# Attention and two gated layers on one core: the order of early DMA issues and pooled sums, and extra identity products in the first two head pairs

### Which function is being tuned?

```python
q_d, k_d, v_d = (t.reshape(B, H, S // 4, 4, D).mean(axis=3) for t in (q, k, v))
out_d = sm_attn(q_d, k_d, v_d)                  # softmax attention on pooled rows
out_up = np.repeat(out_d, 4, axis=2)
scores = np.where(abs(i - j) < 4, scale * q @ k.T, -1e9)
x = out_up + softmax(scores) @ v                # pooled part plus local part
x = x.transpose(0, 2, 1, 3).reshape(B * S, H * D)   # 2304 x 512
y = ((x @ w_a) * (x @ w_b)) @ w_out             # 512 -> 1536 -> 512
h = y @ w_in                                    # 512 -> 1024
solu = h * softmax(h)
out = layer_norm(solu) * g_ln @ w_out2          # 2304 x 512
```

### What was edited?

In the queue, the loads of the first local unit's q and k are issued ahead of the store of batch 0's pooled v, `v_d` is loaded right behind that store, the loads of batch 1's v stand ahead of those of w_out and the second weight block, and the third weight block is issued ahead of the store of batch 1's pooled v. On GpSimd the second half of batch 0's pooled v is summed ahead of `normalise(2)`, and the sums of batch 1's v wait for two normalised pairs in place of four. TensorE gets four groups of three products of the identity with itself, into banks that are written over afterwards.

```diff
@@ SyncE queue
             load_weights(0)
-            load_wo(0)
+            load_unit_q(1, 0)
+            load_unit_k(1, 0)
             store_vd(0, 0)
             store_vd(0, 1)
-            load_unit_q(1, 0)
-            load_unit_k(1, 0)
             load_vd(0)
+            load_raw(1, 2, 0)
+            load_raw(1, 2, 1)
+            load_wo(0)
             load_wo(1)
             load_weights(1)
-            load_raw(1, 2, 0)
-            load_raw(1, 2, 1)
-            load_wo(2)
             load_raw(1, 0, 0)
             load_raw(1, 0, 1)
+            load_wo(2)
+
+            sp.wait_ge(s.x_summed, PPB)
+            load_weights(2)
             store_vd(1, 0)
             store_vd(1, 1)
-
-            sp.wait_ge(s.x_summed, PPB)
-            load_weights(2)
@@ TensorE
+            def keep_busy(dst, count):
+
+                for _ in range(count):
+                    mm(dst[:, 0:128], ident[:, :], ident[:, :], start=True, stop=True)
+
             def head_turn(c):
                 at_least(pe, s.qd_summed, c)
+                if c == 0:
+                    keep_busy(bank(0), 3)
                 pe.wait_ge(q_h_loaded[c], 32)
...
                 at_least(pe, s.kd_ready, c)
+                if c == 0:
+                    keep_busy(bank(6), 3)
                 pe.wait_ge(k_h_loaded[c], 32)
...
             def head_scores(c):
+                at_least(pe, s.h_masked, c)
+                if c < 2:
+                    keep_busy(bank(2), 3)
                 wait_qT(c)
                 pe.wait_ge(s.kT_ready, c + 1)
-                at_least(pe, s.h_masked, c)
@@ GpSimd
             pool_rows(0, 2, 0)
+            pool_rows(0, 2, 1)
             normalise(2)
-            pool_rows(0, 2, 1)
             normalise(3)
             for tau in (2, 0):
 
-                pool.wait_ge(s.hp_normed if tau == 2 else s.x_lo_ready, PPB)
+                if tau == 2:
+                    pool.wait_ge(s.hp_normed, 2)
+                else:
+                    pool.wait_ge(s.x_lo_ready, PPB)
                 for half in range(2):
                     pool_rows(1, tau, half)
```

### What does the profiler show before the change?

How to read it: one execution, slowest core, us unless ns; L and a number is a source line. 1 busy time by engine, 2 the same in 40 slices (tenths; PEclk the granted TensorE clock), 3 DMA queues, 4 the chain that set the end, 5 groups by cost and what they waited for, 6 DMA issues and landing times.

```text
span 797.1 us, 12269 instructions
## 1 busy us (share of the span) xinstructions
PE 759.8 (95%) x4440; PEld 695.7 (87%) x4440; DVE 562.5 (71%) x975; ACT 298.8 (37%) x819; POOL 213.4 (27%) x260
## 2 busy tenths in 40 slices
PE   6856999899999999999999999999999999999998
PEld 5745878889999999999899999999988888888886
DVE  4459989979978788878687876122467667666663
ACT  3432465436253525244343524234322212222222
POOL 2429987719224403032001111112100000000000
PEclk9998999999999999999999999999999999999999
DMA  9798978564977676685755443546111011111111
GB/s 191 161 225 183 214 158 250 195 204 174 294 222 214 241 234 161 166 224 141 214 176 186 137 144 109 171 134 212 53 66 52 29 54 49 31 54 49 31 40 40
DMA packets 96652, 117.27 MB, mean 147 GB/s; under 512 B 19921, under 2 KB 59603, under 8 KB 96593
## 3 DMA queue, kind: packets, MB, share of 16 engines
q1 hardware_dynamic: 81872, 106.98, 47.8%
q10 hardware_dynamic: 14721, 9.51, 4.2%
HBM read 95.62 MB, written 20.84 MB: 146 GB/s over the span
## 4 chain that ended last, share of the span: by engine, by line
PE 78%; DVE 0%; ACT 0%; issue 0%; DVEq 0%
PE psum L851 25%; PE psum L853 24%; PE psum L852 24%; PE psum L963 2%; PE psum L807 1%; PE psum L787 1%; PE psum L797 1%; PE psum L818 1%; PE psum L769 0%; DVE acc L1470 0%; DVE accT L1479 0%; ACT p_pool L1059 0%; ACT out_sb L1262 0%; ACT out_d L1077 0%; DVE ab_f L1381 0%
## 5 line engine op out<-in xcount | busy, mean ns | idle before, releaser
L851 PE MATMUL psum<-x_hi,w_hi 128*128 128x384 f32 x576 | 199.6, 347 | 8.0 <-POOL w_lo L1701 5.6
L853 PE MATMUL psum<-x_hi,w_lo 128*128 128x384 f32 x576 | 194.3, 337 | 0.0
L852 PE MATMUL psum<-x_lo,w_hi 128*128 128x384 f32 x576 | 194.1, 337 | 0.0
L851 PEld LDWEIGHTS psum<-x_hi,w_hi 128*128 128x128 f32 x576 | 109.4, 190 | 12.1 <-POOL w_lo L1701 6.2
L852 PEld LDWEIGHTS psum<-x_lo,w_hi 128*128 128x128 f32 x576 | 109.4, 190 | 0.0
L853 PEld LDWEIGHTS psum<-x_hi,w_lo 128*128 128x128 f32 x576 | 109.2, 190 | 0.0
L1381 DVE TENSOR_TENSOR ab_f<-psum,a_sb 128x384 f32<-128x384 f32 x72 | 39.8, 553 | 89.8 <-PE psum L853 62.9
L851 PE MATMUL psum<-ab_hi,wo_hi 128*128 128x384 f32 x288 | 99.8, 346 | 1.4 <-issue 1.4
L853 PE MATMUL psum<-ab_hi,wo_lo 128*128 128x384 f32 x288 | 96.6, 335 | 0.0
L852 PE MATMUL psum<-ab_lo,wo_hi 128*128 128x384 f32 x288 | 96.4, 335 | 0.0
L1689 POOL TENSOR_TENSOR raw<-raw 96x256 f32<-96x256 f32 x60 | 55.4, 949 | 132.5 <-DMA raw<-in_q 55.1
(11 more groups left out here) (147 smaller groups left out, 1424.7 us busy)
## 6 DMA issues: line engine op xcount, KB each, us to landing
wo_hi<-wo_hi_scratch SPq DMA_DIRECT2D x53, 256.0 KB, 2.7
wo_lo<-wo_lo_scratch SPq DMA_DIRECT2D x53, 256.0 KB, 3.2
k_u<-in_k SPq DMA_DIRECT2D x11, 576.0 KB
v_u<-in_v SPq DMA_DIRECT2D x11, 576.0 KB
k_u<-in_k SPq DMA_DIRECT2D x17, 288.0 KB
v_u<-in_v SPq DMA_DIRECT2D x17, 288.0 KB
wo_raw<-in_moe_w_out SPq DMA_DIRECT2D x19, 256.0 KB, 4.0
raw<-in_v SPq DMA_DIRECT2D x8, 576.0 KB, 8.0
```

Source lines behind the costliest of these rows:

```text
L851: mm(dst, wh, xh, start=first, stop=False, skip_group_check=not check)
L852: mm(dst, wh, xl, start=False, stop=False, skip_group_check=not check)
L853: last = mm(dst, wl, xh, start=False, stop=end, skip_group_check=not check)
```

### How long did it take before?

| | |
|---|---|
| median of 3 runs | 800.18 us (798.28 to 801.35) |
| the profiled execution's own time | 798.9 us |
| its span | 797.1 us |
| TensorE busy, share of the span | 759.8 us, 95% |
| VectorE busy | 562.5 us, 71% |
| VectorE busy, 40 to 50 us | 1.25 of 10 us |
| VectorE busy, 50 to 60, 60 to 70, 70 to 80 us | 9.22, 10.00, 9.96 of 10 us |
| TensorE busy, 40 to 50, 50 to 60, 70 to 80 us | 3.40, 7.76, 4.64 of 10 us |
| granted TensorE clock, 60 to 70 and 70 to 80 us | 1.00, 0.68 |
| DMA engines' mean busy share, 40 to 50 us | 1.10 (211 GB/s) |

### What did the forecast say?

The kernel was taken as bound by TensorE, busy 95% of the span, so its early idle time counts. Terms 6.5 + 2.5 - 0.5 = 8.5 us gave 791.5 us, range 787 to 797.

### What happened to the run time?

Change in run time: -0.86%.

The changed kernel took 793.18 us (median of 4 runs, 792.38 to 794.15) against 800.35 us before (4 runs): ratio 0.9914, 95% interval 0.9891 to 0.9937. It is faster by 0.9%.

A forecast was written before the change was run, and what follows sets the result against it.

The forecast's parts named there:

- The first wait: TensorE's 6.86 us wait for `v_d` ahead of tile 0: claimed to fall away, worth 6 to 7 us.
- The second wait: TensorE's 5.36 us wait in tile 0 for GpSimd's `w_lo`: claimed to go, counted at 2.5 us because VectorE is full.
- The identity products: Twelve added TensorE products, claimed to stand mostly in waits for data and cost 0 to 1 us.
- The other side: Later w_out and second weight block hold ScalarE and tile 0, dummy products delay the head: about 802 us; slower, chance 0.03.

### Why was the prediction right, and where its parts were off?

The forecast was 791.5 us (787 to 797), faster; measured were 793.18 us against 800.35 us before. A second set of runs of the changed kernel gave 792.94 us.

**The main cause.** The kernel is faster because TensorE's two longest waits near its start were waits for work that stood behind other work in an ordered queue, and the change moved that work forward. TensorE is busy 95% of the span, so what it gains there stays. With only the first part (the q and k loads ahead of the store of pooled v, and the second half of v summed ahead of a normalisation) the kernel took 796.7 us against 800.9 us. With only the second part (batch 1's v loaded and summed sooner, the third weight block issued ahead of a store) it took 798.9 us against 800.9 us. In ratios that is 0.58% (0.35 to 0.82) and 0.36% (0.18 to 0.54), and 0.86% for the whole. The sum of the forecast, 6.5 + 2.5 - 0.5 = 8.5 us, came out as 7.2 us.

**The first wait, forecast at 6 to 7 us.** `v_d` was to land near 39 us, when TensorE asks for it. It landed at 40.8 us, the wait fell from 6.86 to 2.60 us in the profile, and tile 0 began 4.9 us sooner; alone, this part measured 4.2 us (4.6 us by the ratio). The reading of the queue was right and the size too large by about 2 us: the store, issued by 29.9 us, had the bytes of the q and k loads ahead of it, and `v_d` could be issued only at 36.8 us, where 35 us had been assumed. Loading batch 0's v still sooner did not help: its sums ended 2.7 us sooner, but the store was issued no sooner behind the q and k loads, `v_d` was used at 42.0 us in place of 40.9 us, the last head pair waited 2.5 and 1.8 us for its own rows, and the time was 793.4 us, the same.

**The second wait, forecast at 2.5 us of the 5.4 us, since VectorE would hold the gates back.** This part alone measured 2.1 us between the medians (2.9 us by the ratio, whose interval is 1.4 to 4.3 us). `w_lo` was ready when TensorE asked, and TensorE reached the third block 11.35 us sooner than before. The forecast had said that VectorE, full from 50 us on, would take back the rest. What took it back first was sharper: one product of VectorE, 0.94 us long when alone, took 5.14 us beside six subtractions of GpSimd that followed each other without a gap, and TensorE waited 2.87 us behind it. With pauses in GpSimd's run, a product that also began just ahead of its subtractions took 1.77 us, and nothing of VectorE in that tile took 1.9 us. So the hold and its cause are shown. (With GpSimd's four subtractions cut short the products took 1.25 and 1.29 us, but neither ran beside the cut ones, so that run shows less.) The hold is not new either. The kernel before has a longer one in the same tile, on a subtraction of VectorE that takes 0.92 us elsewhere; there TensorE did not wait behind it. VectorE's row, before:

```profile
76.13 6.13 DVE L1385 TENSOR_TENSOR ab_lo<-ab_f,ab_hi 128x384 fp32r<-128x384 f32 x1
```

So what the change did was to bring a hold to a place where TensorE needs the gate behind it. A like case may cost later: in the first profile of the changed kernel TensorE stood 2.39 us at 188 us until a subtraction of VectorE that took 2.31 us had ended, again beside GpSimd. TensorE's row of that wait, in the timeline of the changed kernel:

```profile
188.23 0.66 PE L862 MATMUL psum<-ab_hi,wo_hi 128*128 128x384 f32 x1 [2.39 <-issue]
```

VectorE's row, whose end at 188.1 us fits the start of the first (the profile itself names no releaser):

```profile
185.82 2.31 DVE L1396 TENSOR_TENSOR ab_lo<-ab_f,ab_hi 128x384 fp32r<-128x384 f32 x1
```

**Why removing the hold gains nothing.** Here a step of the reasoning on experiments failed. The cut and the pauses were expected to bring 2 to 3 us, and brought none (794.1 and 795.2 us). Nor did the raised clock with 43 more identity products (793.4 us) or the cut of GpSimd's sums of q (794.2 us). In each profile another wait of tile 0 stands in its place: for `w_lo` (4.37 us with pauses, 4.24 us with the higher clock), or for ScalarE, which waited 3.3 to 5.2 us for the fourth and fifth block of w_out. In seven profiles of the changed kernel and its variants those waits ended at 75.0 to 78.2 us and 81.4 to 85.6 us, the sooner ones in the first profile of the changed kernel itself, and the DMA engines there were at a mean share of 0.89 to 1.10 from 50 to 100 us. That fits a tile bound by its loads beside GpSimd's work. No run took bytes out of the queue alone, so this is argued from the rows and not shown. A second reason stands beside it: in the profiles of the five variants that gained nothing here (the cut, the pauses, v sooner, the 43 products, the cut of q's sums) the rows of batch 1's q reached GpSimd at 56.0 to 57.1 us, against 54.4 and 54.5 us in the two profiles of the changed kernel, and so GpSimd began 1.5 to 2.7 us later. With the cut the queue had run 2.4 us later from `v_d` on; for the others the cause is open, and what each edit would have given with the rows in time is not known.

**The identity products, forecast at 0 to 1 us of cost.** Alone they measured 800.7 against 800.9 us, and the change without them 792.2 against 800.9 us, ratio 0.9890 against 0.9914 with them, in intervals that overlap. Their cost of 0.5 us in the forecast's sum is not to be seen: they do nothing that can be measured.

**The other side.** The forecast named as the strongest danger that w_out's first block and the second weight block, now behind batch 1's v, would hold ScalarE and the start of tile 0, at about 802 us. Tile 0 began 4.9 us sooner, with no wait of TensorE for them.

**What came later.** The first profile is 8.8 us ahead at the first turn of tile 1's x and 6.5 us at the end of the span; the wait of 2.39 us at 188 us is as large as the difference. The second profile of the same kernel is 6.9 us ahead at that turn, waits 0.63 us at 188 us, and ends 6.3 us ahead. So single waits of this size differ between executions of one kernel whose spans agree within 0.2 us, and one profile alone does not price them.

### What carries over to other kernels?

When TensorE waits for a small load, read what stands ahead of it in the one queue, bytes and waits alike; moving loads that nothing needs yet to where the queue would wait was worth 0.6% here, with one sum. In a stage where TensorE, VectorE, GpSimd and the loads are all near full, a wait taken away can come back under another name: six further edits to the changed kernel were each aimed at one wait or at the low clock, and none gained. So before tuning one engine's order, look at when the loads land, and take a second profile of the same kernel to see by how much waits and landings move on their own. Order a slow helper's work by when each result is asked for: the same sums moved behind one block's low parts starved a later block and cost 4 us (797.1 us against 792.9 us).

### What did the runs show of the hardware?

**GpSimd can hold VectorE for much longer than one of its instructions.** Products of 128 x 768 elements that take 0.94 us alone took 5.14, 5.13, 7.25 and 7.27 us in different kernels, a subtraction of 128 x 384 took 6.13 and 6.11 us (0.92 us elsewhere), each beside a run of GpSimd subtractions of about 0.70 us each without a gap, and even a TENSOR_SCALAR on 128 x 12 elements took 4.42 us. The Trainium skill, SBUF — State Buffer, section "SBUF: two separate sides", says that the port pair that the two share is a lock and not a split, which whoever starts first holds for the whole instruction while the other blocks. The trace agrees that one blocks the other, though it shows no port, and goes further: the product of 5.14 us began beside a sum of GpSimd, before the first of its six subtractions, and ended during the sixth, so it was held for many instructions and not for one. When GpSimd waited for its own last instruction between pairs, the longest product in that stretch was 1.77 us.

**The granted clock of the record is not the whole story.** Before, the record says 1.00 up to 60 us, yet the first dozen products of tile 0 stand 0.32 us apart, which for 384 columns is the pace of the 1.2 GHz level. They do so after the change too, where the record says 0.50 from 30 to 50 us and 0.76 from 50 to 60 us; later ones stand 0.17 us apart. So the record of before did not have the low level that the products show. The Trainium skill, TensorE: Matmul & The Clock Gate, section "Seeing it yourself", warns that these records have been seen to be unreliable; the rows here agree.

**When the small products of the head get faster is not fixed by the identity products.** In the first profile of the changed kernel they did at about 14 us, and the low pace came back near 28 us; in its second profile they did only near 30 us. With the identity products on the kernel before it was about 33 us. Without any it was about 28 us with only the part on batch 1's v, and not at all in the head of the changed kernel without them, which was as fast (792.2 us). With 43 more of them in the waits the record stayed at 0.94 and 1.00 from 30 to 50 us.
